# Retention, gated layer and expert layer on one core: inverse root in one go, state decayed a step ahead, five ring places, second layer's operand sums on VectorE

## The diff under test

- The ring of keys and values gets five places instead of four; `probs` moves to the memory of the first down-projection weights, whose load therefore waits for the last `outputs`. The small table and the first values are loaded before the second keys.
- `guess_rstd` runs right behind `guess_log`; the two refinement steps of `normalise` become `refine`, which for the last block runs before `c22_sum(0)`.
- The state that a step adds to is decayed one step ahead.
- S3 and S4 of the second layer (k = 2, 3), and the low halves of S3 and S4, go from GpSimd to VectorE, placed between the `post1` of the last tiles and around the second layer's first two units. The order of the operands' halves and of the last unit's tiles changes; the split and the load of the second layer's first down-projection weights come before its up-projection weights, and two up-projection loads come ahead of the next down-projection load.

```diff
+RING = 5
...
-        ring = at("ring", [P, 4, 4, DM], F32, X_HI + XJ)
-        probs = at("probs", [P, 2, H * CH], F32, X_HI + XJ + 32 * KB)
+        ring = at("ring", [P, RING, 4, DM], F32, X_HI + XJ)
+        probs = at("probs", [P, 2, H * CH], F32, WD)
...
 # sync
-                if d == 1:
+                if d == 0:
+                    sp.wait_ge(y_done, NSTEP)
+                elif d == 1:
                     sp.wait_ge(norm_done, 3)
...
             load_keys(0)
             sp.dma_start(decay_mask[:, :], t_decay_mask).then_inc(mask_in, 16)
+            sp.dma_start(small_sb[:, :], small).then_inc(small_in, 16)
+            load_values(0)
             load_keys(1)
-            load_values(0)
-            sp.dma_start(small_sb[:, :], small).then_inc(small_in, 16)
             sp.dma_start(y_decay[:, :], t_y_decay).then_inc(y_decay_in, 16)
             load_values(1)
-            for n in range(2, 4):
+            for n in range(2, RING):
                 load_keys(n)
                 load_values(n)
-            load_w(0)
-            for n in range(4, NSTEP):
-                sp.wait_ge(states_done, n - 3)
+                if n == 3:
+                    load_w(0)
+            for n in range(RING, NSTEP):
+                sp.wait_ge(states_done, n - RING + 1)
                 load_keys(n)
                 load_values(n)
-                if n == 8:
+                if n == 9:
                     load_w(1)
             load_wd(0)
...
-            for f in range(F2):
+            load_wd(F1 // 2)
+            load_w(F1)
+            load_w(F1 + 1)
+            load_wd(F1 // 2 + 1)
+            for f in range(2, F2):
                 load_w(F1 + f)
                 load_wd(F1 // 2 + f)
...
 # gpsimd
             sum_3(1)
             part_lo(1, "A22")
+            part_lo(1, "S3")
             sum_4(1)
-            part_lo(1, "S3")
             part_lo(1, "S4")
...
+            split_wd(F1 // 2)
             split_w(F1)
             part_lo(2, "A11")
-            sum_3(2)
+            part_lo(2, "A22")
             part_lo(2, "A12")
-            sum_4(2)
-            part_lo(2, "S3")
-            part_lo(2, "A22")
-            part_lo(2, "S4")
-            split_wd(F1 // 2)
             split_w(F1 + 1)
             part_lo(3, "A11")
-            sum_3(3)
+            part_lo(3, "A22")
             part_lo(3, "A12")
-            sum_4(3)
-            part_lo(3, "S3")
-            part_lo(3, "A22")
-            part_lo(3, "S4")
             split_wd(F1 // 2 + 1)
...
 # tensor
             unit1(4 * end + 2, None, (end, 0, 0), FIRST)
-            unit1(4 * end + 3, None, (end, 0, 3), (1, 1, 1))
-            for i in range(6, T1N):
+            unit1(4 * end + 3, None, (end, 0, 3), (0, 0, 1))
+            for i in range(4, T1N):
                 tile1(end, 0, i)
...
 # scalar
             for n in range(NSTEP):
-                if n < NSTEP - B and n >= B:
-                    decay_state(n)
+                if 1 <= n and n + 1 < NSTEP - B:
+                    decay_state(n + 1)
                 square(n)
                 if n >= SPB and n % SPB == 0:
                     guess_log(n // SPB - 1)
-                if n >= SPB and n % SPB == 1:
                     guess_rstd(n // SPB - 1)
...
             copy_up(0, "M1", m1)
+            part_hi(1, "A12")
             guess_log(3)
-            part_hi(1, "A12")
...
             part_hi(2, "A11")
             part_hi(2, "S1")
+            part_hi(2, "A22")
             part_hi(2, "S2")
+            part_hi(2, "S3")
             part_hi(2, "A12")
-            part_hi(2, "S3")
-            part_hi(2, "A22")
             part_hi(2, "S4")
             for q in range(Q1, Q1 + 2):
                 unit2(q)
...
                     part_hi(3, "S2")
+                    part_hi(3, "A22")
                     part_hi(3, "A12")
                     part_hi(3, "S3")
-                    part_hi(3, "A22")
                     part_hi(3, "S4")
...
 # vector
-            def normalise(k):
-                j, a = k // 2, k % 2
+            def refine(k):
+
                 mean = bank[7][:, 0:TB]
                 dve.wait_ge(mean_ready, k + 1)
...
+            def normalise(k):
+                j, a = k // 2, k % 2
                 dve.wait_ge(rstd_step, 2 * k + 2)
...
                 if n in (4, 7, 10):
+                    refine((n - 4) // SPB)
                     normalise((n - 4) // SPB)
...
             c11(0)
+            refine(3)
             c22_sum(0)
             normalise(3)
...
-            unit1(4 * end + 3, (end, 0, 3), (1, 1, 1))
+            q = 4 * end + 3
+            c11(q)
+            gated(q, 0)
+            c22_sum(q)
+            post1(end, 0, 3)
+            gated(q, 1)
+            hidden(q, 1)
+            c12(q)
+            post1(end, 0, 4)
+            hidden(q, 0)
+            post1(end, 0, 5)
+            hidden_lo(q, 1)
+            post1(end, 0, 6)
+            hidden_lo(q, 0)
+            post1(end, 0, 7)
             sum_of(2, "S1")
+            post1(end, 1, 0)
             sum_of(2, "S2")
-            post1(end, 0, 6)
-            post1(end, 0, 7)
-            post1(end, 1, 0)
+            post1(end, 1, 1)
+            sum_of(2, "S3")
+            post1(end, 1, 2)
             part_lo(2, "S1")
-            post1(end, 1, 1)
+            post1(end, 1, 3)
             part_lo(2, "S2")
-            for i in range(2, T1N):
-                post1(end, 1, i)
+            post1(end, 1, 4)
+            sum_of(2, "S4")
+            post1(end, 1, 5)
+            part_lo(2, "S3")
+            post1(end, 1, 6)
+            post1(end, 1, 7)
+            part_lo(2, "S4")
...
             part_lo(3, "S1")
             part_lo(3, "S2")
-            for q in range(Q1 + 1, NQ):
+            sum_of(3, "S3")
+            sum_of(3, "S4")
+            q = Q1 + 1
+            post2(q - 1, 0)
+            part_lo(3, "S3")
+            c11(q)
+            post2(q - 1, 1)
+            part_lo(3, "S4")
...
+            for q in range(Q1 + 2, NQ):
                 unit2(q)
```

More of the change, by code:

```diff
@@ L158, in build @@
         bank = [ctx.enter_context(nc.psum_tensor(f"bank{i}", [P, 512], F32)) for i in range(8)]
-        keys_in = [sem(f"keys_in{i}") for i in range(4)]
-        values_in = [sem(f"values_in{i}") for i in range(4)]
+        keys_in = [sem(f"keys_in{i}") for i in range(RING)]
+        values_in = [sem(f"values_in{i}") for i in range(RING)]
         mask_in = sem("mask_in")
@@ L235, in load_keys @@
             def load_keys(n):
-                sp.dma_start(ring[:, n % 4, 0:2, :], qkv[n][:, 0:2, :]).then_inc(keys_in[n % 4], 16)
+                sp.dma_start(ring[:, n % RING, 0:2, :], qkv[n][:, 0:2, :]).then_inc(keys_in[n % RING], 16)
             def load_values(n):
-                sp.dma_start(ring[:, n % 4, 2:4, :], qkv[n][:, 2:4, :]).then_inc(values_in[n % 4], 16)
+                sp.dma_start(ring[:, n % RING, 2:4, :], qkv[n][:, 2:4, :]).then_inc(values_in[n % RING], 16)
             def load_w(c):
@@ L287, in scale_v @@
             def scale_v(n):
-                pool.wait_ge(values_in[n % 4], 16 * (n // 4 + 1))
+                pool.wait_ge(values_in[n % RING], 16 * (n // RING + 1))
                 if n >= 2:
@@ L291, in scale_v @@
                 nc.gpsimd.tensor_tensor(v_scaled[:, n % 2, :].rearrange("p (h e) -> p h e", h=H),
-                                        ring[:, n % 4, 3, :].rearrange("p (h e) -> p h e", h=H),
+                                        ring[:, n % RING, 3, :].rearrange("p (h e) -> p h e", h=H),
                                         v_decay.unsqueeze(2).to_broadcast([P, H, DH]),
@@ L344, in sum_3 @@
             def sum_3(k):
[L345 to L348, removed]
+                pool.wait_ge(x_normal, 8 * k + 8)
                 token_sum(nc.gpsimd, k, "S3").then_inc(sum_ready["S3"], 1)
             def sum_4(k):
-                if k >= 2:
-                    pool.wait_ge(posted, T1N * (F1 - J + k - 2) + 8)
                 pool.wait_ge(x_ready["S2"], k + 1)
@@ L416, in scores @@
             def scores(n):
-                pe.wait_ge(keys_in[n % 4], 16 * (n // 4 + 1))
+                pe.wait_ge(keys_in[n % RING], 16 * (n // RING + 1))
                 if n >= 2:
@@ L422, in scores @@
                         rows, cols = slice(DH * a, DH * a + DH), slice(CH * r, CH * r + CH)
-                        mm = pe.matmul(bank[2 * (n % 2) + a][:, cols], ring[rows, n % 4, 0, cols],
-                                       ring[rows, n % 4, 1, cols], start=True, stop=True)
+                        mm = pe.matmul(bank[2 * (n % 2) + a][:, cols], ring[rows, n % RING, 0, cols],
+                                       ring[rows, n % RING, 1, cols], start=True, stop=True)
                 mm.then_inc(scores_done, 1)
@@ L436, in outputs @@
                             pe.matmul(y[rows, cols], state[rows, n % 2, DH * r:DH * r + DH],
-                                      ring[rows, n % 4, 1, cols], start=r == 0, stop=False, skip_group_check=True)
```

(27 more changed lines are left out.)

## What the kernel has to compute

```python
def _attn_ref(q, k, v):            # B, H, S, D = 2, 8, 768, 64
    gamma = 1.0 - 2.0 ** (-5.0 - np.arange(H, dtype=np.float32))
    for t in range(S):
        state = gamma * state + k[t] (outer) v[t]
        y[:, :, t] = scale * q[t] @ state
def _moe_ref(x, w_gate, w_val, w_out, rms_g):      # 1536 tokens, 512 -> 1536 -> 512
    rms = np.sqrt(np.mean(x * x, axis=-1, keepdims=True) + 1e-06)
    xn = x / rms * rms_g
    g = xn @ w_gate
    silu = g * (1.0 / (1.0 + np.exp(-g)))
    return silu * (xn @ w_val) @ w_out
def _moe2_ref(x, domain_probs, w1, w2):            # 4 experts, 512 -> 1024 -> 512
    p = domain_probs / (domain_probs.sum(-1, keepdims=True) + 1e-09)
    for e in range(4):
        out += p[:, e:e + 1] * (np.maximum(x @ w1[e], 0.0) @ w2[e])
```

## Baseline

| what | value |
|---|---|
| time, median of 3 runs (lowest to highest) | 900.44 us (898.47 to 900.76) |
| the profiled execution's own time | 900.48 us |
| its span in the profile | 898.7 us |
| TensorE matmul busy | 846.2 us (94%), 4816 matmuls |
| VectorE busy | 515.3 us (57%) |
| ScalarE busy | 250.2 us (28%) |
| GpSimd busy | 420.4 us (47%) |
| TensorE in the chain that ended last | 87% |

### Its profile

One profiled execution on the slowest core, in us unless ns is written; L12 is line 12 of the kernel. 1 busy time (PEld: TensorE's weight loads), 2 busy tenths in 40 slices (PEclk: granted clock), 3 DMA queues, 4 the chain that ended last, 5 costly groups with the idle time before them and its releaser, 6 DMA issues.

```text
span 898.7 us, 12801 instructions
## 1 busy us (share of the span) xinstructions
PE 846.2 (94%) x4816; PEld 778.8 (87%) x4816; DVE 515.3 (57%) x827; ACT 250.2 (28%) x490; POOL 420.4 (47%) x440
## 2 busy tenths in 40 slices
PE   5985799999999999749999999999999999999998
PEld 5764699999999999739899989889898889989997
DVE  3684866766666666734545454554545455454545
ACT  2555423222222323332222222222212122222211
POOL 2583664655546373794274522543452254335100
PEclk9997899999999999879999999999999999999999
DMA  9631001010101001000020110011011101101003
GB/s 339 223 110 47 0 25 48 24 47 25 47 24 42 30 24 49 23 23 1 1 95 1 48 47 25 23 47 47 1 47 47 41 8 47 48 0 48 25 0 141
DMA packets 12875, 43.58 MB, mean 48 GB/s; under 512 B 1552, under 2 KB 1552, under 8 KB 12816
## 3 DMA queue, kind: packets, MB, share of 16 engines
q1 hardware_dynamic: 12816, 42.77, 13.5%
HBM read 39.62 MB, written 3.15 MB: 48 GB/s over the span
## 4 chain that ended last, share of the span: by engine, by line
PE 87%; DVE 4%; POOL 3%; ACT 2%; DMA 2%; issue 2%; SPq 0%; DVEq 0%; POOLq 0%
PE bank L483 28%; PE bank L484 28%; PE bank L485 28%; PE bank L465 2%; POOL x_lo L230 1%; DMA ring<-qkv 1%; DVE x_all L822 1%; DMA small_sb<-small 1%; POOL w_lo L320 1%; POOL x_sum L226 1%; ACT L647 1%; PE bank L423 0%; DVE x_all L807 0%; ACT squares L636 0%; DVE x_lo L230 0%
## 5 line engine op out<-in xcount | busy, mean ns | idle before, releaser
L483 PE MATMUL bank<-x_hi,w_hi 128*128 128x384 f32 x784 | 266.7, 340 | 21.2 <-ACT m L666 7.7
L485 PE MATMUL bank<-x_lo,w_hi 128*128 128x384 f32 x784 | 265.4, 339 | 0.0
L484 PE MATMUL bank<-x_hi,w_lo 128*128 128x384 f32 x784 | 265.4, 339 | 0.0
L932 DVE SCALAR_TENSOR_TENSOR out_acc<-bank,p_norm,out_acc 128x512 f32<-128x512 f32 x180 | 134.9, 749 | 130.3 <-PE bank L485 129.8
L483 PEld LDWEIGHTS bank<-x_hi,w_hi 128*128 128x128 f32 x784 | 149.2, 190 | 29.6 <-issue 19.4
L484 PEld LDWEIGHTS bank<-x_hi,w_lo 128*128 128x128 f32 x784 | 149.2, 190 | 5.5 <-issue 0.2
L485 PE MATMUL bank<-wd_lo,h_hi 128*128 128x512 f32 x384 | 151.7, 395 | 0.0
L484 PE MATMUL bank<-wd_hi,h_lo 128*128 128x512 f32 x384 | 151.5, 394 | 0.0
L483 PE MATMUL bank<-wd_hi,h_hi 128*128 128x512 f32 x384 | 149.8, 390 | 0.0
L485 PEld LDWEIGHTS bank<-x_lo,w_hi 128*128 128x128 f32 x784 | 149.1, 190 | 0.0
L320 POOL TENSOR_TENSOR w_lo<-w_raw,w_hi 128x256 fp32r<-128x256 f32 x196 | 144.7, 776 | 2.3
(11 more groups left out here) (69 smaller groups left out, 933.0 us busy)
## 6 DMA issues: line engine op xcount, KB each, us to landing
w_raw<-wu SPq DMA_DIRECT2D x28, 512.0 KB, 4.3
ring<-qkv SPq DMA_DIRECT2D x24, 512.0 KB, 6.4
wd_raw<-wd SPq DMA_DIRECT2D x22, 512.0 KB, 3.5
out<-out_acc SPq DMA_DIRECT2D x12, 256.0 KB, 2.0
decay_mask<-t_decay_mask SPq DMA_DIRECT2D x1, 512.0 KB, 5.3
y_decay<-t_y_decay SPq DMA_DIRECT2D x1, 256.0 KB, 7.6
small_sb<-small SPq DMA_DIRECT2D x1, 32.0 KB, 7.7
```

The source lines that it names most:

```text
L483: pe.matmul(dst, s_hi, m_hi, start=first, stop=False, skip_group_check=True)
L484: pe.matmul(dst, s_lo, m_hi, start=False, stop=False, skip_group_check=True)
L485: return pe.matmul(dst, s_hi, m_lo, start=False, stop=last, skip_group_check=True)
L932: nc.vector.scalar_tensor_tensor(out=to, in0=new, scalar=p, in1=to, op0=ALU.mult, op1=ALU.add).then_inc(posted, 1)
```

## On the chip

The edit saved 1.0% of the run time.

The changed kernel takes 890.3 us (889.13 to 892.34, 4 runs), the kernel before on the same chip 900.3 us: a ratio of 0.9896, with a 95% interval of 0.9878 to 0.9914. It is 10 us faster; the forecast was 884 us, with a range of 875 to 891 us. On another chip the pair gave 889.4 us against 900.6 us, ratio 0.9882 (0.9863 to 0.9902).

What follows compares the result with a forecast made beforehand. TensorE was taken as busy without a break from about 105 us except in the passage between the layers, so only waits there and earlier count. Passage 10.5, guess 5 and refinement 1 sum to 16.5 us: 884 us, range 875 to 891.

Steps and rivals of the forecast that it cites:

- VectorE waits three times, 5.2 us, for the guess; I take 5 us.: Retention, before 105 us: with the exponential straight behind the logarithm the inverse root's guess is in time, giving 5 us.
- The next steps hang on it: Retention: the steps behind the inverse root's guess depend on it, so its waits count; no separate size given.
- 1 us for the earlier refinement of the last block.: Retention's last block: refining the inverse root earlier gives 1 us.
- The fifth ring place gives little.: Loads of keys and values: a fifth place gives little, as the transfer rate itself bounds the first 24 us.
- The passage gives 10.5 us: M6 of the second unit starts near 393 us instead of 403.5 us.: Between the layers: ScalarE's copy of M1 and the product behind it come earlier, giving 10.5 us.
- The three waits of TensorE: Between the layers: 4.8 us for `post1`, 5.0 us for split weights, 7.5 us for ScalarE's copy of M1.
- The first two: Between the layers: TensorE's waits for `post1` (4.8 us) and the split weights (5.0 us) should all but vanish.
- The third: Between the layers: TensorE's 7.5 us wait for ScalarE's copy of M1, held by S4's high half, stays in part.
- The sum: VectorE from 361 us: twelve operand sums and low halves, eight `post1`, some seven first-unit operations, about 30 us.
- The estimate of 1.8 us for one operand operation: VectorE between the layers: 0.95 us alone, up to 2.48 us beside GpSimd, taken as 1.8 us each.
- The other side: Between the layers: VectorE, slowed beside GpSimd, becomes the limit, `post1` late, lower clock, retention gives nothing: near 904 us.

Runs made afterwards that it cites:

- the retention's part of the change: The kernel before with five ring places, new load order, inverse root in one piece and decay ahead, GpSimd's old order for k = 1: 893.0 us, ratio 0.9921.
- the passage's part: The kernel before with only the parts between the two feed-forward layers (sums and low halves on VectorE, new tile, split and load order): 895.3 us, ratio 0.9957.

## Review

### Why the prediction was right in direction and too large in size

The kernel became 10 us faster (ratio 0.9896, interval 0.9878 to 0.9914). The main cause is the inverse root in one piece: with the exponential put back one step later alone, the kernel took 896.1 us instead of 889.4 to 890.3 us, and VectorE's wait for the guess rose from 1.4 to 6.6 us. In all, the retention's part of the change gives 7.6 us by itself, the passage's part 4.0 us by itself, and a swap on GpSimd takes back 1.8 to 2.7 us: 8.9 to 9.8 us, against 10.0 and, on another chip, 11.2 us measured. The forecast was 16.5 us: 6 us for the retention and 10.5 us for the passage. The time lies just inside the range of 875 to 891 us, and only because the retention gave 7.6 us instead of 6.

**"VectorE waits three times, 5.2 us, for the guess; I take 5 us."** Right in mechanism, and in size but for a little: 5.8 to 6.7 us. The waits stood on a chain that TensorE was waiting for (it stood idle 8.1 us for the squares of the last block before the change and 5.2 us after), so they were paid in full.

**"The next steps hang on it", with nothing for the decay.** Missed. With the decay alone back in the step that needs it the kernel took 892.2 us, 1.9 to 2.8 us more, because ScalarE has two table loads of 1.28 us and four activations of half a microsecond in one piece, and VectorE waited 2.4 us for the decayed state. The decay ahead keeps the gain of the guess; what it would earn alone was not run.

**"1 us for the earlier refinement of the last block."** No run changed this alone. In the traces the scaling of the block's tokens starts 1.65 us behind the end of the guess's square instead of 2.14 us, and TensorE's wait in the unit behind it fell from 4.64 to 3.82 us, so some 0.5 to 0.8 us.

**"The fifth ring place gives little."** Right: with four places the kernel took 890.9 us, 0.6 to 1.5 us more, and with the old load order 890.3 us. In the first slice of 22 us the transfers move 339 GB/s before and 344 GB/s after, the most of any slice.

**"The passage gives 10.5 us: M6 of the second unit starts near 393 us instead of 403.5 us."** This step failed; the passage's part gave 4.0 us. That M6 did start at 394.7 us is luck: with the retention's gain in front of the passage it should by the forecast's own sum have started near 387 us. Measured from GpSimd's first split of the second layer's weights, M6 came 4.5 us sooner than before. The three waits of TensorE were named correctly. The first two, for `post1` and for the split weights, shrank (4.8 to 3.3 us, 5.0 to 1.1 us), but did not all but vanish. The third, for ScalarE's copy of M1, was mis-sized: it grew from 7.5 to 9.5 us.

The sum counted VectorE's queue up to the copy as 30 us from 361 us on. It was 34.6 us from the first sum to the end of the last, and it began 1.2 us later in the passage than before, because two more `post1` stood ahead of it and a low half there took 2.1 us beside GpSimd. There were fourteen operand operations ahead of the copy, not twelve, 23.6 us in all. The first unit's seven operations took 6.8 us with their waits for ScalarE, not the 3.9 us of the bare operations, and one `post1` waited 1.0 us for TensorE. The estimate of 1.8 us for one operand operation was fair: 23.6 us / 14 = 1.7 us.

**What held the gain back.** ScalarE works in program order, and the copy of M1, which frees a PSUM bank, stood behind the high halves of two sums that came last on VectorE. With the copies of M1 and M6 ahead of these two halves alone the kernel took 883.7 us, 5.7 to 6.6 us less, and the wait fell from 9.5 to 2.2 us, with VectorE's operations as slow as before. With the passage's 4.0 us this is about the gain that the prediction had counted on. Moving the sums to VectorE without touching ScalarE's order could only shorten the queue in front of the copy; with the sums back on GpSimd the wait was 12.0 us and the time 3.0 us longer (892.4 us).

**The clock.** Behind the 9.5 us of standing idle TensorE was granted half speed, its level of 1.2 GHz, and the first matmul took 0.66 us. The table by stretches of the changed kernel (stretch, its length, busy us of TensorE, its weight loads, VectorE, ScalarE, GpSimd; granted clock; share and rate of the transfers) has a clock of 0.50 there:

```profile
390.00:400.00 10.00, 5.26 (x16) 5.02 (x17) 5.85 (x5) 3.00 (x5) 9.12 (x8) 0.50 0.01 2
```

Behind the wait of 2.2 us, in the kernel with the copies ahead, the first matmul took 0.41 us, but the next ten 0.52 us each from 386.6 us on, with a granted clock of 0.52 between 388 and 390 us; from 390 us on it was 1.00. With GpSimd's order of two operations in the first layer put back as well (882.0 us) it stayed at 1.00 behind the same wait. The lower clock belongs to the price of the waits; the runs do not separate it.

**The swap that nobody priced.** The prediction said nothing of GpSimd making the low half of S3 before the sum S4 in the first layer. By it GpSimd worked beside both of VectorE's low halves of the hidden values, and these took 4.28 us instead of 2.65 us. ScalarE waited for VectorE's product behind them, copied M1 only then, and TensorE stood idle 2.8 us. ScalarE's own wait for S4 grew to 2.4 us, but ended before that. With the old order alone the kernel took 887.6 us, and TensorE's wait was 0.3 us.

**The other side.** The forecast named VectorE slowed by GpSimd as the way to 904 us. It gave no sum for that time. The slowing is real and was paid for: with GpSimd's work there reduced to 8 columns the fifteen operations on VectorE took 14.7 us instead of 24.9 us, and the kernel 878.8 us, 10.6 to 11.5 us less. How much of this is VectorE's speed and how much GpSimd's own shorter work, that run does not separate. The way to 904 us did not come about, since the waits for `post1` still became shorter (3.3 us) and the retention gave its part. The Trainium skill, GPSIMD Engine Reference, Specifications, says that GpSimd shares its SBUF interfaces with VectorE, with contention for VectorE's instructions that have two SBUF inputs. The traces agree: `x_sum` and `x_lo`, with two inputs in SBUF, took 0.94 to 2.61 us each in the same passage, while `post1`, with one input in PSUM, took 0.54 to 0.56 us each time.

### What to carry to other kernels

Follow a wait to the operation that ends it, then ask what stands ahead of that operation in its own engine's list: a copy of half a microsecond that frees a PSUM bank belongs ahead of halves that wait for sums on another engine. When one part of a change moves the start of a later stage, measure the later stage from a point that the change in it cannot move, or the earlier part's gain is booked to it (or, as with the high half of A11 here, the other way round). Work moved from GpSimd to VectorE costs more than its time alone suggests as long as GpSimd stays busy beside it, and an operation that closes up on one engine (the guess in one piece) can make a neighbour in the same list late, so both have to be moved together.

### What the runs showed of the hardware

- An operation with two SBUF inputs on VectorE (128x768 float32) takes 0.95 us alone and 1.0 to 2.6 us while GpSimd works; two in a row took 4.44 us. With GpSimd almost idle, fifteen of them averaged 0.98 us.
- GpSimd is slowed too: two low halves took 4.59 us beside VectorE's in the changed kernel, and 3.56 us in the kernel with the sums back on GpSimd, whose VectorE was idle then.
- Waits of TensorE of 9.5 us and, in the run with GpSimd quiet, of 4.2 us were followed by matmuls at half clock (0.66 us for the first one). Behind one of 2.2 us the first took 0.41 us; in one kernel the clock then fell to half for some 3 us, in another it stayed at full speed behind the same wait.
